# Decayed attention with routed experts: alpha loaded once and scanned backwards, a search over joined slots, small operands in PSUM

### What is the reference?

```python
# 1. attention with a decaying state: B, H, S, D = 4, 8, 768, 48, float32
for t in range(S):
    state = alpha[:, :, t, :, None] * state + einsum('bhd,bhe->bhde', k[:, :, t], v[:, :, t])
    y[:, :, t] = einsum('bhd,bhde->bhe', q[:, :, t], state)
# 2. x = y as 3072 tokens x 384; routing to 8 experts, 384 tokens each
order = argsort(-(x @ w_gate).flatten())
for idx in order:                       # greedy, highest logit first
    tok, e = idx // 8, idx % 8
    if assigned[tok] >= 0 or counts[e] >= 384: continue
    assigned[tok] = e; counts[e] += 1
out[assigned == e] = maximum(x[assigned == e] @ w1[e], 0) @ w2[e]     # F = 1024
# 3. a gated layer over all tokens, 384 -> 1536 -> 384
g = x @ w_gate; silu = g * sigmoid(g)
out = (silu * (x @ w_val)) @ w_out
```

### What was edited?

Four parts. (1) Alpha is in memory once for each unit. The second scan reads the same tile backwards, so that its pairs come out in reversed order; the reversed copy is no longer loaded, and a unit has 1541 columns in place of 2052. (2) At the start of a later phase, VectorE numbers the free tokens of each partition and joins them into 10 slots; the rounds compare and count over the slots. The phase has one step fewer. (3) Several small operands of the routing lie in unused columns of a PSUM bank, and the two halves of the token matmuls run in one step. (4) The gated product is written to PSUM, and ScalarE and VectorE read it there.

```diff
-BACK_AT = ALPHA_AT + PAIRS * SEG
-QKA = BACK_AT + PAIRS * P
+QKA = ALPHA_AT + PAIRS * SEG + 1
...
-                dve.reciprocal(undecay_starts[:, :, 0], decay[b][:, :, P]).then_inc(ends_ready, 1)
+                dve.reciprocal(undecay_starts[:, :, 0], decay[b][:, ::-1, P]).then_inc(ends_ready, 1)
...
                 dve.tensor_tensor_scan(k_und[u % 2][:, :, :].rearrange("p a t -> p (a t)"),
-                                       qka_in[u % BUFFERS][:, BACK_AT:QKA],
+                                       qka_in[u % BUFFERS][:, QKA - 1:ALPHA_AT:-1],
                                        undecay_starts[:, :, :].rearrange("p a t -> p (a t)"), 0.0,
                                        ALU.mult, ALU.add).then_inc(undecay_ready, 1)
...
-                dve.tensor_tensor(k_und[u % 2][:], part(u, 1), k_und[u % 2][:], ALU.mult).then_inc(k_ready, 1)
+                back = k_und[u % 2][:, :, 0:P]
+                dve.tensor_tensor(back, part(u, 1), back, ALU.mult).then_inc(k_ready, 1)
...
+        if s == 0:
+            link(dve.tensor_scalar(self.free, self.best[:], -0.1 * BIG, None, ALU.is_gt))
+            link(dve.tensor_tensor_scan(self.place, self.free, self.zeros[:], 0.0, ALU.add, ALU.add))
+            link(dve.tensor_tensor(self.place_of, self.place, self.free, ALU.mult))
+            link(dve.tensor_copy(self.expert_numbers, self.numbers[:, 1:E + 1]))
+            link(dve.tensor_copy(self.best_of, self.best[:]))
+            link(dve.tensor_tensor(self.held, self.place_of.unsqueeze(1).broadcast_to(by_slot),
+                                   self.numbers[:, 1:SLOTS + 1].unsqueeze(2).broadcast_to(by_slot), ALU.is_equal))
+            link(dve.tensor_tensor(self.numbered, self.choice[:],
+                                   self.expert_numbers.unsqueeze(1).broadcast_to(te), ALU.mult))
+            link(dve.tensor_reduce(self.number, self.numbered, AX_X, ALU.add))
+        if s == 1:
+            for of, into in ((self.best_of, self.slot_best), (self.number, self.slot_number)):
+                link(dve.tensor_tensor(self.held_part, self.held, of.unsqueeze(1).broadcast_to(by_slot), ALU.mult))
+                link(dve.tensor_reduce(into, self.held_part, AX_X, ALU.add))
+            se = [P, SLOTS, E]
+            link(dve.tensor_tensor(self.slot_choice[:], self.slot_number.unsqueeze(2).broadcast_to(se),
+                                   self.numbers[:, 1:E + 1].unsqueeze(1).broadcast_to(se), ALU.is_equal))
-        if s % 3 < 2 and s < take:
-            self.compare(dve, FINE_TILES[s % 3], self.fine_cuts[:, n, :])
+        if self.SEARCH <= s < take and not finding:
+            self.compare(dve, self.slot_best, slice(0, SLOTS), self.fine_cuts[:, n, :])
...
-        if s % 3 == 1 and s < take:
-            for i, tiles in enumerate(FINE_TILES):
-                pe.wait_ge(self.over_cut_ready, 2 * self.rounds_before(p) + 2 * n + i + 1)
-                for t in range(tiles.start, tiles.stop):
-                    mm = pe.matmul(self.ps_count, self.at_row[:, t, :], self.choice[:, t, :],
-                                   start=(t == 0), stop=(t == TILES - 1))
+        if self.SEARCH <= s < take and not finding:
+            pe.wait_ge(self.over_cut_ready, ROUNDS + self.rounds_before(p) + n + 1)
+            for j in range(SLOTS):
+                mm = pe.matmul(self.ps_count, self.at_row[:, j, :], self.slot_choice[:, j, :],
+                               start=(j == 0), stop=(j == SLOTS - 1))
             mm.then_inc(self.cuts_counted, 1)
...
-        if s in (take + 3, take + 4):
-            i = s - take - 3
-            pe.wait_ge(self.at_row_ready, 2 * p + i + 1)
-            for t in range(i * TILES // 2, (i + 1) * TILES // 2):
-                mm = pe.matmul(self.ps_token, self.at_row[:, t, :], ...)
+        if s == take + 4:
+            for i in range(2):
+                pe.wait_ge(self.at_row_ready, 2 * p + i + 1)
+                for t in range(i * TILES // 2, (i + 1) * TILES // 2):
+                    mm = pe.matmul(self.ps_token, self.at_row[:, t, :], ...)
...
-                    act.copy(u_high[:, j % 2, :], act_out[:, j % 2, :]).then_inc(u_high_ready, 1)
+                    act.copy(u_high[:, j % 2, :], ps_up[j % 2][0][:, 0:CAP]).then_inc(u_high_ready, 1)
...
-                    dve.tensor_tensor(act_out[:, j % 2, :], act_out[:, j % 2, :], ps_up[j % 2][1][:, 0:CAP],
+                    dve.tensor_tensor(ps_up[j % 2][0][:, 0:CAP], act_out[:, j % 2, :], ps_up[j % 2][1][:, 0:CAP],
                                       ALU.mult).then_inc(gated_ready, 1)
                     dve.wait_ge(u_high_ready, n)
-                    dve.tensor_tensor(u_low[:, j % 2, :], act_out[:, j % 2, :], u_high[:, j % 2, :].bitcast(F32),
+                    dve.tensor_tensor(u_low[:, j % 2, :], ps_up[j % 2][0][:, 0:CAP], u_high[:, j % 2, :].bitcast(F32),
                                       ALU.subtract).then_inc(u_low_ready, 1)
```

More of the change, by code:

```diff
@@ L62, in attention @@
         decay_starts = sb("decay_starts", [P, PAIRS, SEG])
-        undecay_starts = sb("undecay_starts", [P, PAIRS, P])
+        undecay_starts = sb("undecay_starts", [P, PAIRS, SEG])
         q_dec = [sb(f"q_dec{b}", [P, PAIRS, P]) for b in range(B)]
-        k_und = [sb(f"k_und{r}", [P, PAIRS, P]) for r in range(2)]
+        k_und = [sb(f"k_und{r}", [P, PAIRS, SEG]) for r in range(2)]
         state = [sb(f"state{b}", [P, PAIRS, D]) for b in range(B)]
@@ L93, in attention @@
         alpha0_in = sem("alpha0_in")
-        back0_in = sem("back0_in")
         qk0_in = sem("qk0_in")
@@ L135, in load_v @@
                 sp.dma_start(v_in[b][:], v[u]).then_inc(v_loaded[b], 16)
-            for cols, landed in ((slice(ALPHA_AT, BACK_AT), alpha0_in), (slice(BACK_AT, QKA), back0_in),
-                                 (slice(0, ALPHA_AT), qk0_in)):
+            for cols, landed in ((slice(ALPHA_AT, QKA), alpha0_in), (slice(0, ALPHA_AT), qk0_in)):
                 sp.dma_start(qka_in[0][:, cols], qka[0, :, cols]).then_inc(landed, 16)
@@ L199, in decays @@
                     dve.wait_ge(qka_loaded[r], 16 * (u // BUFFERS + (r > 0)))
-                dve.tensor_tensor_scan(decay[b][:, :, :].rearrange("p a t -> p (a t)"), qka_in[r][:, ALPHA_AT:BACK_AT],
+                dve.tensor_tensor_scan(decay[b][:, :, :].rearrange("p a t -> p (a t)"), qka_in[r][:, ALPHA_AT:QKA - 1],
                                        decay_starts[:, :, :].rearrange("p a t -> p (a t)"), 0.0,
@@ L214, in undecays @@
                 dve.wait_ge(ends_ready, u + 1)
-                if u == 0:
-                    dve.wait_ge(back0_in, 16)
                 dve.tensor_tensor_scan(k_und[u % 2][:, :, :].rearrange("p a t -> p (a t)"),
-                                       qka_in[u % BUFFERS][:, BACK_AT:QKA],
+                                       qka_in[u % BUFFERS][:, QKA - 1:ALPHA_AT:-1],
                                        undecay_starts[:, :, :].rearrange("p a t -> p (a t)"), 0.0,
@@ L385, in scores_of @@
                         rows = slice(HALF * g, HALF * g + D)
-                        mm = pe.matmul(ps_scores[j % 2][g][:, a * P:(a + 1) * P], k_und[j % 2][rows, a, :],
+                        mm = pe.matmul(ps_scores[j % 2][g][:, a * P:(a + 1) * P], k_und[j % 2][rows, PAIRS - 1 - a, 0:P],
                                        q_dec[b][rows, a, :], start=True, stop=True)
@@ L399, in keys_of @@
                 for a in range(PAIRS):
-                    tr = pe.transpose(ps_k[:, a * P:(a + 1) * P], k_und[j % 2][:, a, :], idt[:, :])
+                    tr = pe.transpose(ps_k[:, a * P:(a + 1) * P], k_und[j % 2][:, PAIRS - 1 - a, 0:P], idt[:, :])
                 tr.then_inc(kt_ready, 1)
@@ L506, in lay_out_attention @@
     seg[..., 1:] = aa
-    back = np.zeros((CH, B, 2, D, PAIRS, P), np.float32)
-    back[..., 1:] = aa[..., :0:-1]
     flat = lambda a: a.reshape(CH, B, 2, D, -1)
-    rows = np.concatenate([flat(qq), flat(kk[..., ::-1]), flat(seg), flat(back)], axis=-1)
-    pad_seg, pad_back = np.ones((PAIRS, SEG), np.float32), np.ones((PAIRS, P), np.float32)
-    pad_seg[:, 0] = pad_back[:, 0] = 0.0
+    rows = np.concatenate([flat(qq), flat(kk[..., ::-1, ::-1]), flat(seg)], axis=-1)
+    pad_seg = np.ones((PAIRS, SEG), np.float32)
+    pad_seg[:, 0] = 0.0
     qka = np.zeros((CH, B, 2, HALF, QKA), np.float32)
-    qka[..., ALPHA_AT:] = np.concatenate([pad_seg.reshape(-1), pad_back.reshape(-1)])
-    qka[:, :, :, :D] = rows
+    qka[..., ALPHA_AT:QKA - 1] = pad_seg.reshape(-1)
+    qka[:, :, :, :D, 0:QKA - 1] = rows
     vv = np.ascontiguousarray(v.reshape(B, H, CH, P, D)[:, :, :, ::-1].transpose(2, 0, 3, 1, 4)).reshape(UNITS, P, DM)
@@ L537 @@
 FINE_ROUNDS = 3
-FINE_TILES = (slice(0, 15), slice(15, TILES))
+SLOTS = 10
 BITS = 4
@@ L542 @@
 STEPS = (1 << BITS) - 1
-QUICK_LINKS = 38
+QUICK_LINKS = 53
 EXACT_LINKS = 8 + 4 + 6 * (DIGITS - 1) + 17
@@ L564 @@
 class QuickRouting:
-    TAKE = 3 * FINE_ROUNDS
+    SEARCH = 2
+    TAKE = SEARCH + 2 * FINE_ROUNDS
     STEPS_A_PHASE = TAKE + 7
```

(69 more changed lines are left out.)

### What did one profiled run look like?

The page is one execution under the profiler, slowest core; times in us unless marked ns, Lnnn a source line. Parts: engine busy times, 40 slices in busy tenths (PEclk is TensorE's granted clock), DMA queues, the critical chain, the costliest instruction groups (busy, mean ns, idle before and its releaser), DMA issues.

```text
span 865.3 us, 17267 instructions
## 1 busy us (share of the span) xinstructions
PE 829.7 (96%) x6409; PEld 790.0 (91%) x6409; DVE 551.8 (64%) x1043; ACT 301.2 (35%) x605; POOL 276.4 (32%) x263
## 2 busy tenths in 40 slices
PE   8999993898989999999999999999999999999995
PEld 5888882698989999999999999999999999999995
DVE  8999987658855675567556755675567556742332
ACT  2566652431333333333333333333323332333221
POOL 3222210398825060506050605060506150604001
PEclk9999996899999999999999999999999999999998
DMA  8899952400310130013001300130013001300000
GB/s 324 318 375 361 339 196 79 141 2 34 98 52 18 46 109 28 18 50 105 27 18 54 101 27 18 50 105 27 18 48 106 27 18 55 100 27 18 2 1 31
DMA packets 26002, 77.26 MB, mean 89 GB/s; under 512 B 3824, under 2 KB 10480, under 8 KB 23152
## 3 DMA queue, kind: packets, MB, share of 16 engines
q1 hardware_dynamic: 19440, 62.67, 20.4%
q0 software_dynamic: 3072, 9.44, 3.3%
q10 hardware_dynamic: 3456, 4.72, 1.5%
HBM read 67.38 MB, written 9.44 MB: 89 GB/s over the span
## 4 chain that ended last, share of the span: by engine, by line
PE 75%; DVE 5%; issue 2%; ACT 1%; POOLq 0%; POOL 0%; DVEq 0%; ACTq 0%
PE ps_up L1666 44%; PE ps_acc L1666 27%; PE ps_turn_again L923 1%; DVE quick_at_row L861 1%; PE ps_up L1759 1%; DVE act_out L1631 1%; DVE u_low L1634 1%; ACT u_high L1570 1%; PE ps_turn L1672 1%; PE ps_turn_again L943 0%; DVE act_out L1627 0%; PE ps_turn_again L803 0%; DVE quick_at_row L773 0%; PE ps_up L1672 0%; DVE quick_got L885 0%
## 5 line engine op out<-in xcount | busy, mean ns | idle before, releaser
L1470 POOL TENSOR_TENSOR w_low<-w_raw,w_high 128x384 fp32r<-128x384 f32 x120 | 150.4, 1281 | 229.1 <-ACT w_high L1551 228.2
L1666 PE MATMUL ps_up<-z_high,gated_high 128*128 128x384 f32 x576 | 199.0, 345 | 0.2 <-DVE z_low L1622 0.2
L1666 PE MATMUL ps_up<-z_high,gated_low 128*128 128x384 f32 x576 | 195.3, 339 | 0.0
L1666 PE MATMUL ps_up<-z_low,gated_high 128*128 128x384 f32 x576 | 192.9, 335 | 0.0
L1570 ACT CAST u_high<-act_out 128x384 fp32r<-128x384 f32 x96 | 49.2, 513 | 192.0 <-DVE act_out L1631 188.7
L1666 PEld LDWEIGHTS ps_up<-z_high,gated_high 128*128 128x128 f32 x576 | 108.4, 188 | 0.6 <-issue 0.5
L1666 PEld LDWEIGHTS ps_up<-z_high,gated_low 128*128 128x128 f32 x576 | 108.5, 188 | 0.0
L1666 PEld LDWEIGHTS ps_up<-z_low,gated_high 128*128 128x128 f32 x576 | 108.2, 188 | 0.0
L1666 PE MATMUL ps_acc<-gated_high,u_high 128*128 128x384 f32 x288 | 97.5, 339 | 3.3 <-DVE u_low L1634 3.3
L1666 PE MATMUL ps_acc<-gated_high,u_low 128*128 128x384 f32 x288 | 97.0, 337 | 0.0
L1666 PE MATMUL ps_acc<-gated_low,u_high 128*128 128x384 f32 x288 | 97.0, 337 | 0.0
(11 more groups left out here) (180 smaller groups left out, 1482.1 us busy)
## 6 DMA issues: line engine op xcount, KB each, us to landing
w_raw<-in_experts SPq DMA_DIRECT2D x64, 384.0 KB, 2.9
qka_in<-in_qka SPq DMA_DIRECT2D x22, 1026.0 KB, 8.1
gated_raw<-in_gated SPq DMA_DIRECT2D x12, 576.0 KB, 8.7
v_in<-in_v SPq DMA_DIRECT2D x24, 192.0 KB, 8.2
x_rows<-y_rows ACTq DMA_DIRECT2D x24, 192.0 KB, 6.4
qka_in<-in_qka SPq DMA_DIRECT2D x2, 512.0 KB, 6.2
qka_in<-in_qka SPq DMA_DIRECT2D x1, 514.0 KB, 6.4
out<-o_tok,to_rows POOLq DMA_INDIRECT x24
```

The source lines that it names most:

```text
L1470: part = pool.tensor_tensor(w.low[:, m % RING, cols], w.raw[:, m % RING, cols], w.high[:, m % RING, cols].bitcast(F32), ALU.subtract)
L1666: mm = pe.matmul(acc, lhs[a], rhs[b], start=(first and i == 0), stop=(last and i == 2))
```

### How fast was the old version?

| | before |
|---|---|
| median time, 3 runs | 867.28 us (866.97 to 867.56) |
| profiled execution | 867.19 us, span 865.3 us |
| PE busy | 829.7 us, 96% |
| PE weight load busy | 790.0 us, 91% |
| DVE busy | 551.8 us, 64% |
| ACT busy | 301.2 us, 35% |
| POOL busy | 276.4 us, 32% |
| mean granted TensorE clock | 0.982 |
| read from HBM | 67.38 MB |

### What was expected?

TensorE was taken to set the time almost everywhere. Savings of 7.9 us (counting), 0.5 (joined token matmuls), 0.3 (gated product) and 2.0 (start) sum to 10.7: 867.3 - 10.7 = 856.6 us, range 852.5 to 861.0.

### Did it help?

About level: a run takes 0.26% less time than it did.

The changed kernel takes 866.31 us (median of 20 runs, 864.44 to 867.56), the kernel before 868.16 us in the same sessions (20 runs, 866.68 to 869.80). The ratio is 0.9974, 95% interval 0.9968 to 0.9980: 0.26% faster, where 1.2% was forecast. The profiled execution took 865.13 us, its span is 863.3 us, and its mean granted TensorE clock 0.976.

What follows compares the result with a forecast made beforehand.

Steps and rivals of the forecast that it cites:

- the new steps and the operands moved to PSUM: Experts: about 4 us a phase of new VectorE steps, and operands moved to PSUM, hide behind TensorE and cost nothing.
- a chain a little too slow: Gated product read from PSUM: subtraction drops from 619 to about 556 ns; TensorE waits four times, 3.3 us; saves 0.3 us.
- The counting: Experts' search rounds: 14 of 24 small matmuls fewer, 0.38 us in 21 rounds, 7.9 us; joined token matmuls 0.5 us.
- The start: Attention start: a quarter fewer loaded bytes, earlier identity and VectorE save 2.0 of 3.3 us of TensorE waits.
- The scan that reads backwards: Attention: at twice its 1.23 us, VectorE paces 22 units, 27 us more, kernel about 884 us; chance of slower 0.04.

### Why was the prediction right on the side and wrong on the size?

**The main cause.** The change was forecast to take 10.7 us off (867.3 to 856.6 us, range 852.5 to 861.0) and took about 2 us off. What was missing is one stall in the first expert: a VectorE instruction on 24 elements with both inputs in SBUF lasted 10.14 us beside 27 back-to-back GpSimd subtractions that read SBUF. TensorE idled 8.7 us, and its next nine matmuls, at half clock (1.2 GHz), took 3.0 us in place of 1.6 (9 x 0.175), which is 1.4 us more. With GpSimd's subtractions there replaced by memsets, which read nothing and are short, the kernel took 855.89 us in place of 866.31 us. With the subtractions kept but each made to wait for the end of the last, it took 859.01 us.

**That the new steps and the operands moved to PSUM hide behind TensorE: this step failed.** The prediction put VectorE's work, about 4 us of new steps for each expert, at nothing. It summed VectorE's durations and took it for granted that an instruction takes its usual time. VectorE's total busy time is indeed harmless (536.3 us after, 551.8 before). But an instruction with two SBUF inputs was held here for the rest of a run of GpSimd's subtractions (10.14 us), while TensorE had 4.7 us of other work. The cost was one event, which no average shows: the first expert took 10.6 us more than a later one (96.24 against 85.67 us from one z_low, the low part of the gated layer's input, to that of the next expert), where the prediction had nothing. The Trainium skill, "SBUF — State Buffer", "Who interferes with whom", says that a VectorE instruction with two SBUF inputs contends with a GpSimd instruction that reads SBUF, because its second input comes through a read interface that the two share. The traces agree that such instructions are held beside GpSimd's subtractions. The same page of the Trainium skill, "Summary: rules for kernel authors", says that the second of the two to issue fully blocks until the first finishes. Here ten more subtractions started and ended while VectorE waited, and the measurement decides.

**The warning stood in the kernel before.** TensorE waited there four times, 3.3 us in all, for the low part of the gated product, and the prediction priced this as a chain a little too slow: 0.3 us. It took the subtraction's 619 ns for its usual time, to fall to 556 from PSUM. But 619 was the mean of 96: 91 of them took 0.56 us, as from PSUM, and five in the first expert took 0.72 to 3.86 us. The longest wait of the four was 2.2 us, and behind it stands the longest of the five (timelines of VectorE and GpSimd in the kernel before):

```profile
237.33 3.86 DVE L1634 TENSOR_TENSOR u_low<-act_out,u_high 128x384 fp32r<-128x384 f32 x1 [0.58 <-ACT u_high L1570]
...
236.88 3.89 POOL L1470 TENSOR_TENSOR w_low<-w_raw,w_high 128x384 fp32r<-128x384 f32 x4
```

The first expert of the kernel before had 4.5 us of TensorE waits (3.0 for that product, 1.5 for a routing step) between its z_low and the next, and that distance was 91.78 us against 86.40 in the later ones, 5.4 us more. The change removed these waits, the larger part of its gain outside the counting, and the one long stall took it all back: 96.24 us. Without GpSimd's subtractions the distance is 86.03 us.

**The counting: mechanism right, size too large.** Counting over 10 slots in place of 24 tiles, with the token matmuls joined, was put at 8.4 us over seven phases, 1.2 us each. Measured is 0.73 us for each later expert (86.40 to 85.67), 0.76 us before the first z_low and 0.39 us in the last distance: 5.5 us in all, if the first expert, where the stall covers it, gained what the later ones did (0.76 + 6 x 0.73 + 0.39). The matmuls themselves cost what was said: a group of 24 held TensorE 0.62 us, one of 10 holds it 0.26. But a phase has three such groups, and the third stood between the last product of an expert and the gated layer, where TensorE must wait for z_low in any case. The 24 matmuls had filled this gap. In the kernel before:

```profile
368.17 0.76 PE L923 MATMUL ps_turn_again<-quick_choice,quick_at_row 128*128 128x8 bf16 x24
368.79 0.42 PE L1666 MATMUL ps_up<-z_high,gated_high 128*128 128x384 f32 x1
369.05 0.34 PE L1666 MATMUL ps_up<-z_high,gated_low 128*128 128x384 f32 x1
```

In the changed kernel one small matmul stands there, and the gap is open:

```profile
369.44 0.34 PE L1702 MATMUL ps_acc<-h_low,w_high 128*128 128x384 f32 x1
369.62 0.18 PE L964 MATMUL ps_turn_again<-quick_ones,quick_cut_full 99*128 99x1 bf16 x1
369.96 0.41 PE L1702 MATMUL ps_up<-z_high,gated_high 128*128 128x384 f32 x1 [0.17 <-DVE z_low L1658]
370.21 0.34 PE L1702 MATMUL ps_up<-z_high,gated_low 128*128 128x384 f32 x1
```

From 369.62 to 370.21 pass 0.59 us; in the kernel before, the group of 24 and the product behind it took 0.62 + 0.26 = 0.88. So its place gave back 0.29 us, and the third group of 10 now stands earlier, where it costs 0.36 us: each group of 10, as the one at 354.11 us, and the slower product behind it take 0.26 + 0.27, less an ordinary step of 0.175. The sum of the three is near 0.7 us and not 1.1.

**The start: right, and a little smaller than said.** A quarter less to load was to save 2.0 us by shorter waits for the first scores and the identity. The waits between 8 and 60 us fell from 3.3 to 1.4 us, and the experts began 1.53 us earlier.

**The sum of the terms.** Measured are 1.5 us at the start, 5.5 for the counting and 5.4 for the first expert's old waits and what they cost, less 10.6 for the new stall: near 2 us. Without GpSimd's subtractions the kernel takes 855.89 us, close to the forecast 856.6, but that is luck: the counting gave 2.9 us less than forecast (8.4 - 5.5), and the end of the old waits 5.1 more (5.4 - 0.3).

**The scan that reads backwards: the feared rival did not come.** It was the named way to 884 us, at twice the usual 1.23 us. It takes the same time as before:

```profile
61.88 1.22 DVE L212 TENSOR_TENSOR_SCAN k_und<-qka_in,undecay_starts 128x516 f32<-128x516 f32 x1
```

The true rival was another one, and was not named: VectorE held by GpSimd. With a single small operand of the compares left in SBUF the same change took 905.63 us, 4.4% slower than before. So a chance of 0.04 for slower was low for a kernel whose margin hung on where such operands lie.

**What stays open.** Why one VectorE instruction with two SBUF inputs gets its turn after one subtraction and another is held for the whole run. In the kernel before, more than a dozen such instructions of the first expert waited at most 0.9 us each, beside the same kind of run; in the changed kernel the first one was held. What decides is not the instruction (five different ones were held), nor its size (24 to 990 columns), nor how long GpSimd had run undisturbed: 16 us in the changed kernel, but three subtractions where a compare of the kernel before waited 0.3 us (at 353.57 us), and not even one where a compare was held 5.9 us with the slots' best logits in SBUF. That compare is recorded from 267.08 us and the first subtraction from 267.35; until 267.33 GpSimd was issuing a store. Nor does a single trace for each kernel show how often the hold comes: of four runs with the spaced subtractions one took 863.28 us. That the spacing works points to the overlap of GpSimd's back-to-back instructions, and is no proof of it. Whether GpSimd's reading or its mere work holds VectorE was not separated either: the run with memsets took away the reading and most of the work.

### What carries over to other kernels?

Before an instruction of VectorE is called hidden, look at what GpSimd does beside it: where GpSimd reads SBUF in a long unbroken run, VectorE instructions with two SBUF inputs may be held until the run ends, and taking such instructions away one by one only passed the wait on to the next (865.98 us with one of them reading PSUM, 866.31 with none changed). Breaking the run gave back 7.3 us; moving it, or clearing the whole stretch of such instructions, was not measured. A "longest" in the list of waits that is far above its mean is an event to be looked up, not a chain to be trimmed. And the mean time of an instruction is not its usual time: here 619 ns stood for 91 instructions of 0.56 us and five delayed ones. Matmuls that are taken out save nothing where they fill a wait that was there anyway.

### What did the runs show of the hardware that was not expected?

A waiting VectorE instruction can be passed by many GpSimd instructions: ten subtractions, 0.95 to 0.97 us apart, went by in the changed kernel. VectorE instructions with one input in PSUM kept their usual 0.56 us beside the same run (u_low at 192.61 us). A tensor-scalar instruction with one SBUF tensor and an SBUF output is held as well (8.71 us for 24 elements); with its output in PSUM it took its usual 0.24 us beside the same run. The Trainium skill, "SBUF — State Buffer", "Who interferes with whom", says that tensor-scalar instructions can enter a mode that uses two ports, and that VectorE contends with GpSimd in it; the trace agrees on the contention and does not show the mode. The scan over 516 elements takes 1.22 us backwards and 1.23 forwards.
